# Softmax denominator: the addition of 1e-9 moved from ScalarE to VectorE

**Profiler page.** One profiled execution on the slowest core, in us unless ns is written; L12 is line 12 of the kernel. 1 busy time (PEld: TensorE's weight loads), 2 busy tenths in 40 slices (PEclk: granted clock), 3 DMA queues, 4 the chain that ended last, 5 costly groups with the idle time before them and its releaser, 6 DMA issues.

```text
span 860.1 us, 13127 instructions
## 1 busy us (share of the span) xinstructions
PE 797.4 (93%) x4386; PEld 681.4 (79%) x4387; DVE 554.2 (64%) x1091; ACT 427.6 (50%) x994; POOL 330.4 (38%) x234
## 2 busy tenths in 40 slices
PE   4679999999999999999999999938999999999995
PEld 3568888888889878888888899836888888888884
DVE  4766666658666766677667433454776767957852
ACT  6549877666667567646775664642211132132000
POOL 4538873324333333324333322354043251353200
PEclk9999999999999999999999999978999999999998
DMA  8851111112111211112100300226653536635110
GB/s 328 301 183 47 46 47 47 46 46 84 46 46 47 75 54 47 46 39 77 51 33 1 136 1 1 94 92 223 242 164 105 206 109 210 212 112 189 49 38 24
DMA packets 33458, 84.89 MB, mean 99 GB/s; under 512 B 3744, under 2 KB 4544, under 8 KB 33408
## 3 DMA queue, kind: packets, MB, share of 16 engines
q1 hardware_dynamic: 18064, 42.52, 15.0%
q10 hardware_dynamic: 12224, 31.46, 10.6%
q0 software_dynamic: 3120, 10.26, 3.1%
HBM read 71.86 MB, written 12.37 MB: 98 GB/s over the span
## 4 chain that ended last, share of the span: by engine, by line
PE 83%; DVE 8%; ACT 4%; issue 2%; DMA 1%; POOL 1%; SPq 0%; DVEq 0%; POOLq 0%; ACTq 0%
PE ps_h L373 22%; PE acc L388 19%; PE ps_h L488 14%; PE acc L507 14%; PE ps_s L340 5%; DVE probs L717 3%; PE ps_p L350 3%; PE misc L357 2%; PE acc L496 2%; PE misc L403 2%; DVE u_sb L745 1%; PE misc L479 1%; ACT probs L595 1%; PE misc L396 1%; DVE neg_max L709 1%
## 5 line engine op out<-in xcount | busy, mean ns | idle before, releaser
L1010 POOL TENSOR_TENSOR g_lo<-u_sb,g_hi 128x384 fp32r<-128x384 f32 x96 | 97.3, 1013 | 282.2 <-DVE g_hi L756 282.1
L373 PE MATMUL ps_h<-xT_hi,w_hi 128*128 128x384 f32 x384 | 133.4, 347 | 2.6 <-DVE xT_lo L739 2.6
L606 ACT ACTIVATE u_sb<-u_sb 128x384 f32<-128x384 f32 x96 | 50.3, 524 | 165.7 <-DVE u_sb L745 163.9
L373 PE MATMUL ps_h<-xT_hi,w_lo 128*128 128x384 f32 x384 | 129.8, 338 | 0.0
L373 PE MATMUL ps_h<-xT_lo,w_hi 128*128 128x384 f32 x384 | 129.7, 338 | 0.0
L388 PE MATMUL acc<-w_hi,g_hi 128*128 128x512 f32 x288 | 116.0, 403 | 3.0 <-ACT rows L618 2.1
L388 PE MATMUL acc<-w_hi,g_lo 128*128 128x512 f32 x288 | 114.8, 399 | 0.0
L388 PE MATMUL acc<-w_lo,g_hi 128*128 128x512 f32 x288 | 114.1, 396 | 0.0
L745 DVE TENSOR_SCALAR u_sb<-ps_h 128x384 f32<-128x384 f32 x96 | 53.4, 556 | 85.0 <-PE ps_h L373 85.0
L1047 POOL TENSOR_TENSOR w_lo<-stage,w_hi 128x1024 f32 (+1 forms) x32 | 75.7, 2394 | 35.2 <-ACT w_hi L556 25.6
L556 ACT ACTIVATE w_hi<-stage 128x1024 f32 (+1 forms) x32 | 31.6, 1048 | 110.3 <-issue 92.2
(11 more groups left out here) (163 smaller groups left out, 1722.4 us busy)
## 6 DMA issues: line engine op xcount, KB each, us to landing
stage<-in_pack SPq DMA_DIRECT2D x44, 480.0 KB, 3.4
stage<-in_w ACTq DMA_DIRECT2D x32, 512.0 KB, 4.5
stage_w<-in_w ACTq DMA_DIRECT2D x28, 512.0 KB, 4.2
x_row<-dispatched_x SPq DMA_DIRECT2D x22, 258.0 KB
w_loaded<-in_w_in SPq DMA_DIRECT2D x8, 512.0 KB, 8.3
w_loaded<-in_w_out SPq DMA_DIRECT2D x8, 512.0 KB, 5.9
dispatched_x<-x2T SPq DMA_DIRECT2D x8, 258.0 KB, 5.1
stage_w<-in_w SPq DMA_DIRECT2D x4, 512.0 KB, 6.6
```

Of the source, the lines that this page charges most:

```text
L373: mm = pe.matmul(ps_h[f % 2][:, 0:CHUNK], w[:, o:o + P], x[:, c % 2, k, :], start=(k == 0 and w is w_hi and x is xT_hi), stop=(k == KD - 1 ...
L606: nc.scalar.activation(u, u, ACT.Exp).then_inc(u_ready, 1)
L1010: nc.gpsimd.tensor_tensor(g_lo[:, n % RING, :], u_sb[:, n % RING, :], g_hi[:, n % RING, :].bitcast(F32), ALU.subtract).then_inc(g_lo_done, 1)
```

**Timings so far.**

- three runs: 861.87, 865.89, 865.92 us (median 865.89)
- profiled execution, its own time: 861.87 us, span 860.1 us
- busy: PE, PEld, DVE, ACT, POOL: 93%, 79%, 64%, 50%, 38% of the span
- PE busy in 5 to 20 us: 7.11 of 15 us
- PE busy in 20 to 35 us: 10.61 of 15 us
- PE busy in 56 to 160 us: 101.91 of 104 us
- PE busy in 300 to 476 us: 171.62 of 176 us
- mean granted clock of TensorE: 0.984
- `sums_eps<-sums` on ACT: 48 times, 206 ns median, first start 11.7, last 477.2 us
- `rsum<-sums_eps` on DVE: 48 times, 164 ns median

**Computes.**

```python
# attention: 4 batches, 8 heads, 576 positions, head size 64
scores = scale * np.matmul(q, k.transpose(0, 1, 3, 2))
# heads 0-3: 0 <= rel < 32; heads 4-7: 0 <= rel < 128 and rel % 4 == 0
scores = np.where(masks[None, :, :, :], scores, -1000000000.0)
scores = scores - np.max(scores, axis=-1, keepdims=True)
attn = np.exp(scores)
attn = attn / (np.sum(attn, axis=-1, keepdims=True) + 1e-09)
x = np.matmul(attn, v)             # laid out as 2304 tokens x 512
# first MLP: 512 -> 2048 -> 512
h = x @ w_in
g = h * np.tanh(softplus(h))
x = g @ w_out
# second MLP: top-1 routing over 8 experts, 512 -> 1024 -> 512
e = np.argmax(x @ w_gate, axis=1)
out = gate_w * sigmoid(x @ w_output_gate)[e] * (np.maximum(x @ w1[e], 0) @ w2[e])
```

**Patch.** ScalarE no longer computes `sums_eps`, nor waits for its own exponentials and for the reciprocal of two groups earlier. VectorE waits for the exponentials, adds 1e-9 to the four sums of each query, signals `eps_done`, waits for it, and goes on with the reciprocal as before.

```diff
                 ins.then_inc(probs_ready, 1)
-                act.wait_ge(probs_ready, G + 1)
-                if G > 1:
-                    act.wait_ge(rsum_done, G - 1)
-                nc.scalar.activation(sums_eps[:, r, :], sums[:, r, :], ACT.Copy, bias=1e-9).then_inc(eps_done, 1)
...
             def normalise(G):
                 r = G % 2
+                dve.wait_ge(probs_ready, G + 1)
+                nc.vector.tensor_scalar(sums_eps[:, r, :], sums[:, r, :], 1e-9, None, ALU.add).then_inc(eps_done, 1)
                 dve.wait_ge(eps_done, G + 1)
                 nc.vector.reciprocal(rsum[:, r, :], sums_eps[:, r, :]).then_inc(rsum_done, 1)
                 dve.wait_ge(rsum_done, G + 1)
```

**Predicted.** A VectorE and TensorE chain of waits was taken to bound the prologue, TensorE's nearly unbroken work the stretch to 477 us; 1.6 - 0.1 + 1.5 = +3.0 us on 865.9 gave 868.9 us, 80% range 864.5 to 872.5.

**Effect.** Slower: a run takes 3.0% more time than it did.

| | before | after |
|---|---|---|
| median of 5 runs | 865.53 us (861.87 to 865.92) | 890.40 us (888.35 to 893.33) |
| profiled execution: its own time, its span | 861.87 us, 860.1 us | 892.42 us, 890.6 us |
| mean granted clock of TensorE | 0.984 | 0.972 |
| PE busy in 56 to 160 us | 101.91 of 104 us | 88.47 of 104 us |
| PE busy in 300 to 476 us | 171.62 of 176 us | 170.91 of 176 us |

The kernel became slower by 24.9 us: the ratio is 1.0295, 95% interval 1.0266 to 1.0324.

What follows compares the result with a forecast made beforehand.

Steps and rivals of the forecast that it cites:

- the prologue's chain of waits: Prologue, up to 52 us: a VectorE and TensorE loop, period 4.49 us; eight normalisations on it, 0.20 us each, +1.6 us.
- less 0.1 for ScalarE: First groups: ScalarE starts the next split earlier, giving back perhaps 0.1 us.
- 1.5 us for the rounds: 52 to 477 us: most extra steps hide behind TensorE's matmuls; longer waits for the multiply add +1.5 us.
- 12 waits of TensorE: 52 to 477 us: TensorE's transposes wait for the multiply, 7.0 us in all; each wait grows by up to 0.20 us.
- the size of the added step: VectorE's extra step per group: about 0.20 us, from the reciprocal's start to the dependent multiply's.
- the overlap: 52 to 477 us: TensorE is busy nearly all the time, so most extra VectorE steps hide behind its matmuls.
- the strongest way to a slowdown: VectorE meets GpSimd's subtractions more often; slow multiplies leave waits of half a microsecond in eight or so further groups: 873 us.
- ScalarE's exponentials end late: In three or four of the 12 waits, ScalarE's lost 0.21 us cancels the 0.20 us that VectorE gains.
- its saved 0.21 us: ScalarE's add leaves the softmax chain: worth nothing in the prologue's loop, perhaps 0.1 us gained in the first groups.
- the sum of the prediction: Whole kernel: 1.6 - 0.1 + 1.5 = +3.0 us on 865.9 us, +0.35%.

**Why the prediction was wrong.**

**What was forecast.** 868.9 us (864.5 to 872.5), most likely no change beyond 0.5%. Attention's 48 groups are normalised nine in a prologue and the others in rounds of matmul work. The sum had 1.6 us for eight added VectorE steps of 0.20 us on the prologue's chain of waits, less 0.1 for ScalarE, and 1.5 us for the rounds, where 12 waits of TensorE would each grow a little and the other steps hide behind matmuls. Measured were 890.40 us against 865.53, 24.9 us more.

**The main cause.** The addition of 1e-9 on VectorE is a scalar addition from one tile to another in SBUF, the on-chip memory that holds the tiles. It did not get through in the midst of a GpSimd subtraction (the low part of a split matrix): 954 ns in the median, up to 2055, for 4 elements per partition. In 39 of the 48 groups it took over 0.2 us, and each of these ended 0.01 to 0.04 us after a GpSimd subtraction did. When it ended, GpSimd started its next operation, the reciprocal left it alone, and in the first round the multiply behind the reciprocal waited for that one too: 2.60 us for 0.69 us of work. There TensorE, which had been busy without a gap, waited 2.32 us per group. With the addition made as a reduction over pairs at the same place with the same waits, the step took 147 ns in the median and 156 at most, and the kernel 869.94 us against 866.14: 21 of the 25 us were gone.

**The step that failed: the size of the added step.** The prediction took it from the reciprocal on the same tile, 0.20 us from its start to that of the next operation, as if any tiny VectorE operation cost the same. A reciprocal never waited for GpSimd (177 ns at most); a scalar addition does. With it failed the overlap: the term of 1.5 us for all rounds measured 24.4 us in the first round alone, by the traces. The trace before had the warning: the multiply took 0.69 us in some groups and over 1.5 us in others (the prediction has 1.6). The prediction saw this and named it as the strongest way to a slowdown, at half a microsecond in each of eight or so groups, 873 us; the place was right, but the cost was 1.7 to 5.4 us in each of seven groups. It did not ask whether the new operation belonged to the kind that waits. It also had ScalarE's exponentials end late in three or four of the 12 waits; in the trace before VectorE waited for ScalarE's addition once in 48 groups, for 0.4 us.

Here is that wait in a later round of the kernel before (timeline: start us, us, engine, line, operation, out<-in):

```profile
144.85 1.69 POOL L1005 TENSOR_TENSOR stage_lo<-stage,qk_hi 128x704 fp32r<-128x704 f32 x1 [0.50 <-ACT qk_hi L589]
...
145.58 1.51 DVE L717 TENSOR_TENSOR probs<-probs,rsum 96x512 f32<-96x512 f32 x1
```

and here what took its place after the change:

```profile
172.28 1.70 POOL L1003 TENSOR_TENSOR stage_lo<-stage,qk_hi 128x704 fp32r<-128x704 f32 x1 [0.25 <-ACT qk_hi L589]
...
173.04 0.96 DVE L711 TENSOR_SCALAR sums_eps<-sums 96x4 f32<-96x4 f32 x1
...
174.25 0.69 DVE L715 TENSOR_TENSOR probs<-probs,rsum 96x512 f32<-96x512 f32 x1
```

Before, GpSimd's subtraction ended at 146.54 and the multiply at 147.09. After, the addition waits (to 174.00, GpSimd's end being 173.98), and the multiply no longer does. One wait was exchanged for another of nearly the same end, so the 32 groups behind the first round cost nothing: the delay against the trace before was 27.9 us at group 15 and 27.5 us at the last.

**Why the first round lost it all.** Only there does GpSimd have two operations in a row at this place, its subtraction for the next group and one for the MLP weights (after group 15's it has none for the weights left). The delay grew from 3.5 to 27.9 us within seven groups. A group took 14.02 us for 10.01: 2.32 us with TensorE idle, waiting for the multiply, and 1.69 us because TensorE's granted clock was 0.88 in that stretch. Of its two levels, 1.2 and 2.4 GHz, the matmuls right behind the wait ran at the lower one for 2.45 us and more (one began every 0.32 us for 0.17). With GpSimd's weight subtractions moved away from that place, both waits were shorter (addition 0.49 us for 0.97, multiply 1.93 us for 2.60), the clock stayed at 1.00, a group took 11.4 us, and the changed kernel took 878.81 us against 869.49 for the kernel before with the same move. That two waits are needed for the 4 us is shown by the groups that had one: group 15 of the changed kernel (addition 1.05 us, multiply 0.69) took 10.72 us to the next group's addition, and group 10 of the kernel with the move (0.98 and 0.69) took 10.68 us, against 10.01 before. A whole run with one wait in every group of the first round was not made.

**What ScalarE gave back.** The prediction counted its saved 0.21 us as harmless or slightly good. It was neither: with the addition simply left out (reciprocal straight from the sums) the kernel took 868.86 us against 866.14, 2.7 us more. ScalarE's addition had held back the split of the next group and with it GpSimd's subtraction, so that the multiply began at 114.96 us and GpSimd at 115.19. With ScalarE free sooner, GpSimd began first, by 0.09 us at group 11 and by 0.97 us at the next, when the late multiply had held back TensorE and VectorE but not ScalarE. Both halves are needed for the whole loss: with ScalarE's addition kept and a scalar addition of 0.0 added on VectorE, the first round kept its 10.0 us per group, and the kernel lost 10.3 us (by its trace 4.0 us in the prologue and 8 us behind the first round); with ScalarE's addition gone and no scalar addition it lost 2.7 to 3.8 us.

**What was right.** In the prologue the period of the chain went from 4.49 to 4.68 us, 0.2 us per group, where GpSimd was not in the way. The rest of the 3.5 us there came mostly from the first two groups, whose multiplies took 1.98 and 2.59 us beside GpSimd, for 0.69 and 1.30 before. Either half of the change alone made about as much of them: with the addition left out these two multiplies took 2.17 and 2.86 us and made 2.2 us of delay (a further 1.1 us was a later start of that execution), and with ScalarE's addition kept and a step on VectorE added, 2.6 to 2.8 us had gathered by group 2. The prediction had counted 0.1 us as a gain there. And the sum of the prediction, +3.0 us, was near for the kernel that it in fact described, one with a step on VectorE that does not wait: +3.8 us with the reduction. But that is partly luck: by the trace of that kernel the prologue made 3.2 us where the sum had 1.5, and the rounds 0.9 us net (2.9 us in the first, some of it won back later) where it had 1.5.

**Which operations waited.** The scalar addition ended at 111.65 us with GpSimd's operation at 111.62, the multiply of two tiles waited as well, and the reduction took 147 ns with GpSimd busy beside it. The Trainium skill, "SBUF — State Buffer", section "Who interferes with whom", says that VectorE and GpSimd share one pair of SBUF ports as an exclusive lock, and that whoever comes second is fully blocked. A `tensor_scalar` or a copy can take the pair, if its operands meet certain conditions, a `tensor_tensor` with both inputs in SBUF contends with GpSimd's reads, and a `tensor_reduce` on trn2 never does. By that rule the trace agrees. The runs show which kinds waited; that a shared port is the reason is the page's word. Read before the prediction, this rule would have named the operation that was mis-sized.

**What to carry to other kernels.**

Before a small operation is moved to VectorE, look at what GpSimd does at that moment, and price the operation by its kind and by where its input lies, not by its size: here 4 elements per partition cost 0.15 us as a reduction and about 1 us as a scalar addition, while the clamp, a scalar operation that reads what matmuls wrote (PSUM), took 0.56 us at most beside GpSimd. A chain of two waiting operations with a gap between them is worse than one, since GpSimd starts its next operation in the gap: 4.0 us per group here, against 0.7 for one wait. And the small operation that is taken away may have been what kept another engine from going first.

**What the runs showed that I had not expected.**

- A scalar addition of 96x4 took from 155 to 2055 ns, by what GpSimd was doing, and a reciprocal of the same tile 173 to 177 ns.
- The giving way goes both ways: with the multiply waiting in the first round of the kernel without the addition, GpSimd's next subtraction took 2.84 us, for 2.36 in the changed kernel.
- With an idle time of 2.32 us every 14 us TensorE's granted clock was 0.88 over the stretch; with one of 1.17 us every 11.4 us it was 1.00.
